# The hash codes of the next head one slot earlier on TensorE and ScalarE, and another order of work on GpSimd

**Trace summary.** The page is one execution under the profiler, slowest core; times in us unless marked ns, Lnnn a source line. Parts: engine busy times, 40 slices in busy tenths (PEclk is TensorE's granted clock), DMA queues, the critical chain, the costliest instruction groups (busy, mean ns, idle before and its releaser), DMA issues.

```text
span 627.0 us, 9235 instructions
## 1 busy us (share of the span) xinstructions
PE 560.7 (89%) x3200; PEld 523.3 (83%) x3200; DVE 367.6 (59%) x631; ACT 335.0 (53%) x683; POOL 240.4 (38%) x220
## 2 busy tenths in 40 slices
PE   2788888888889888887599999999999999999997
PEld 1687777777778777876599999999998999889996
DVE  2477777778788777788697736435402356124450
ACT  1687768778877788886552745454401331223221
POOL 3605474566656545722698000000079653000000
PEclk9999989999999999998799999999999999999999
DMA  8869666555555665411310000000042000100002
GB/s 209 238 170 272 140 141 138 113 113 128 128 104 115 135 140 115 102 26 26 114 47 1 1 0 0 0 0 0 1 177 67 1 1 0 75 27 2 1 1 101
DMA packets 34232, 49.66 MB, mean 79 GB/s; under 512 B 16144, under 2 KB 18448, under 8 KB 34192
## 3 DMA queue, kind: packets, MB, share of 16 engines
q1 hardware_dynamic: 33744, 48.96, 30.9%
q10 hardware_dynamic: 448, 0.20, 0.2%
HBM read 23.93 MB, written 3.19 MB: 43 GB/s over the span
## 4 chain that ended last, share of the span: by engine, by line
PE 79%; DVE 8%; issue 5%; ACT 5%; DMA 1%; SPq 1%; ACTq 0%; POOL 0%; DVEq 0%; POOLq 0%
PE st L555 24%; PE turn L555 15%; PE st L499 8%; PE turn L510 8%; PE o_ps L525 8%; PE o_ps L555 6%; PE m_ps L555 6%; PE m_ps L480 3%; DVE turned_lo L839 2%; DVE wa_hi L864 2%; ACT turned_hi L677 2%; DVE row_min L833 2%; ACT prob L670 1%; PE m_ps L486 1%; ACT xq L660 1%
## 5 line engine op out<-in xcount | busy, mean ns | idle before, releaser
L833 DVE TENSOR_REDUCE row_min<-st 128x1 f32<-128x768 f32 x96 | 91.3, 952 | 60.4 <-PE st L499 60.4
L677 ACT ACTIVATE turned_hi<-turn 128x384 fp32r<-128x384 f32 x192 | 83.8, 487 | 44.6 <-PE turn L510 43.5
L839 DVE TENSOR_TENSOR turned_lo<-turn,turned_hi 128x384 fp32r<-128x384 f32 x192 | 97.6, 549 | 11.2 <-ACT turned_hi L677 11.0
L670 ACT ACTIVATE prob<-st,row_min 128x768 f32<-128x768 f32 x96 | 86.8, 904 | 16.3 <-DVE row_min L833 15.7
L510 PE MATMUL turn<-ident,prob 128*128 128x128 f32 x576 | 82.5, 279 | 5.3 <-DVE turned_lo L839 5.3
L510 PEld LDWEIGHTS turn<-ident,prob 128*128 128x128 f32 x576 | 67.0, 142 | 16.6 <-issue 11.2
L499 PE MATMUL st<-xk,xq 128*128 128x384 f32 x192 | 51.9, 352 | 28.2 <-issue 26.9
L525 PE MATMUL o_ps<-turned_hi,v_pair 128*128 128x384 f32 x192 | 74.2, 386 | 3.0 <-DVE o_sb L848 3.0
L525 PE MATMUL o_ps<-turned_lo,v_pair 128*128 128x384 f32 x192 | 65.4, 341 | 0.0
L499 PEld LDWEIGHTS st<-xk,xq 128*128 128x128 f32 x192 | 34.6, 192 | 33.1 <-issue 32.9
L426 POOL TENSOR_SCALAR x_hi<-x_t 128x384 fp32r<-128x384 f32 x16 | 9.2, 577 | 126.7 <-PE st L555 114.6
(11 more groups left out here) (202 smaller groups left out, 1372.8 us busy)
## 6 DMA issues: line engine op xcount, KB each, us to landing
raw<-in_q_t SPq DMA_DIRECT2D x16, 192.0 KB, 4.5
raw<-in_k_t SPq DMA_DIRECT2D x16, 192.0 KB, 4.9
v_raw<-in_v SPq DMA_DIRECT2D x16, 192.0 KB, 4.9
xk<-part_hi SPq DMA_DIRECT2D x16, 192.0 KB, 3.2
xq<-part_hi SPq DMA_DIRECT2D x16, 192.0 KB, 3.6
yk<-part_hi SPq DMA_DIRECT2D x16, 192.0 KB, 3.9
yq<-part_hi SPq DMA_DIRECT2D x16, 192.0 KB, 4.0
yq<-part_lo SPq DMA_DIRECT2D x16, 192.0 KB, 4.1
```

Source lines behind the costliest of these rows:

```text
L670: act.activation(prob[:, g % T, :].rearrange("p (c k) -> p c k", c=2), st[g % 2][:, :, 0:HALF], ACT.Exp, scale=-1.0, bias=row_min[:, t:t + ...
L677: act.activation(turned_hi[:, u % 3, n * HALF:(n + 1) * HALF], turn[n][:, 0:HALF], ACT.Copy).then_inc(hi_done, 1)
L833: dve.tensor_reduce(row_min[:, g % T:g % T + 1], st[g % 2][:, :, 0:HALF], AX_XY, ALU.min).then_inc(min_done, 1)
L839: dve.tensor_tensor(turned_lo[:, u % 3, cols], turn[n][:, 0:HALF], turned_hi[:, u % 3, cols].bitcast(F32), ALU.subtract).then_inc(lo_done, 1)
```

**Timings so far.**

| | before |
|---|---|
| time, median of 3 (us) | 628.27 |
| profiled execution's own time / span (us) | 628.84 / 627.0 |
| granted TensorE clock, mean | 0.986 |
| TensorE busy | 560.7 us, 89% |
| VectorE busy | 367.6 us, 59% |
| ScalarE busy | 335.0 us, 53% |
| GpSimd busy | 240.4 us, 38% |

**Reference program.**

```python
q_bits = (np.einsum('bhsd,dk->bhsk', q, proj) > 0)
k_bits = (np.einsum('bhsd,dk->bhsk', k, proj) > 0)
q_bucket = np.sum(q_bits * powers, axis=-1)      # 6 bits
k_bucket = np.sum(k_bits * powers, axis=-1)
mask = q_bucket[:, :, :, None] == k_bucket[:, :, None, :]
scores = np.where(mask, scale * np.matmul(q, k.transpose(0, 1, 3, 2)), -1000000000.0)
scores = scores - np.max(scores, axis=-1, keepdims=True)
attn = np.exp(scores)
attn = attn / (np.sum(attn, axis=-1, keepdims=True) + 1e-09)
attn_out = np.matmul(attn, v)
```

**Change tried.** On TensorE the two pick products of the next head go from slots 2 and 4 to slots 1 and 3; its bit products stay in slot 0. On ScalarE `threshold` goes from slot 1 to slot 0, `key_codes` from slots 2 and 4 to 1 and 3, `query_codes` from 3 and 5 to 2 and 4. On GpSimd the splits of q and k (two heads ahead) and of v (one head ahead) stand before the scaling of the output, where they stood behind it.

```diff
--- before.py
+++ after.py
@@ -412,12 +412,12 @@
             split_qk(1)
             split_v(0)
             for h in range(n_heads + 2):
-                if h >= 2:
-                    scale_output(h - 2)
                 if h + 2 < n_heads:
                     split_qk(h + 2)
                 if h + 1 < n_heads:
                     split_v(h + 1)
+                if h >= 2:
+                    scale_output(h - 2)
                 if 0 <= h - FIRST_WEIGHTS < WEIGHT_PARTS:
                     weight_columns(h - FIRST_WEIGHTS)
 
@@ -539,9 +539,9 @@
                 if h + 1 < n_heads:
                     if t == 0:
                         bit_products(h + 1)
-                    if t == 2:
+                    if t == 1:
                         code_product(h + 1, 0)
-                    if t == 4:
+                    if t == 3:
                         code_product(h + 1, 1)
                 if s >= TO_VALUES:
                     values(s - TO_VALUES)
@@ -708,11 +708,11 @@
                 if s < TILES:
                     exponential(s)
                 if h + 1 < n_heads:
-                    if t == 1:
+                    if t == 0:
                         threshold(h + 1)
+                    if t == 1 or t == 3:
+                        key_codes(h + 1, t // 2)
                     if t == 2 or t == 4:
-                        key_codes(h + 1, t // 2 - 1)
-                    if t == 3 or t == 5:
                         query_codes(h + 1, t // 2 - 1)
                 if s == TILES:
                     act.wait_ge(mu_loaded, 32)
```

**Effect.** New time over old: 0.9475, so faster.

| | before | after |
|---|---|---|
| time, median (us) | 630.26 (626.56 to 633.27, 4 runs) | 596.47 (593.71 to 601.48, 4 runs) |
| ratio to before, 95% interval | | 0.9475 (0.9387 to 0.9564) |
| profiled execution's own time / span (us) | 628.84 / 627.0 | 597.7 / 595.9 |
| TensorE busy | 560.7 us, 89% | 556.1 us, 93% |
| VectorE / ScalarE busy (us) | 367.6 / 335.0 | 366.1 / 336.2 |

The kernel is about 5% faster; timed a second time, beside the experiments, the ratio was 0.953 (0.9498 to 0.9562). The forecast was 606 us, with a range of 600 to 613: the gain was larger than forecast.

What follows compares the result with a forecast made beforehand. TensorE was taken to set attention's pace, idle once per head for ScalarE's last query code. 1.68 - 0.2 = 1.5 us in 15 heads, 22 us; 628.3 - 22 = 606 us, 8 times in 10 between 600 and 613.

Steps and rivals of the forecast that it cites:

- main cause: Attention, change of head: TensorE's first scores wait for ScalarE's last query code, 26.9 us in all; moved one slot earlier, the wait vanishes.
- 1.68 us idle, less 0.2 us that comes back, in 15 heads: 22 us: TensorE at each change of head: 1.68 us idle goes, 0.2 stays as transposes wait for VectorE's turned_lo pair; 22 us saved.
- 2.1 to 2.3 us: ScalarE: how much earlier one slot puts the last query code, about where the key code stood, at 202.11.
- GpSimd's new order is neutral: GpSimd in attention: work for 10.21 us of a 17.70 us head, no wait looked at ends with it; no effect.
- VectorE may bind earlier and leave 1 us per head, 613 us: VectorE, nearly gapless from weight part to end of head, may bind earlier; 1 us gain per head left, 613 us.
- a lower clock is the way to lose the gain: Denser TensorE granted about 0.91 clock over 260 us of attention: 22 us lost, 628 us; slower by over 1%: chance 0.02.

**Why the forecast had the direction and the main cause right and the size wrong.**

**The main cause.** TensorE waited once per head for ScalarE's last query code of the next head, 26.9 us in 15 waits in the trace before; after, that wait is gone. Moving only this activation one slot forward in the kernel before took it from 628.2 to 606.0 us; putting only this activation back in the changed kernel took it up to 621.9 us from 597.8. That is shown from both sides. The remaining 8 us came with the earlier threshold, pick products and other codes together with GpSimd's new order. A lower clock in the kernel before is no rival for the main part: its trace has one such fall, which cost two heads 2.0 us together.

**The step "1.68 us idle, less 0.2 us that comes back, in 15 heads: 22 us".** The mechanism was right, and the term was sized too small in both parts. The 1.68 us was read at one change of head; in the heads whose weight cast on VectorE is short the wait is 1.84 us, and the mean is 1.79. The 0.2 us was to come back because the next transposes need VectorE's pair of lower parts. They need only its first operation to begin, and that one, at 0.55 us each, was through at about 203.8 (an estimate from the start at 203.25), before scores started at 203.4 would be at 204.1. After the change the transposes show no such wait, and the shortest head went from 16.55 to 14.65 us, 1.9 us less and not 1.5. The whole chain of codes, moved without GpSimd's order, took the kernel to 603.3 us, 25 us and not 22. (The code was to move by "2.1 to 2.3 us"; the two starts it was read from, 202.11 and 204.47, are 2.36 us apart, which changes nothing in the sum.)

The one activation moved alone gave 22.1 us, the forecast's figure, and that is in part luck. The shortest head fell by 1.3 us and not by 1.5; the rest is that fewer heads were long: 13 heads together were 4.1 us above 13 times the shortest, and 7.6 us before. The 0.20 us that the transposes did wait in that kernel had another cause, two codes in a row that delay ScalarE's `turned_hi`.

**The step "GpSimd's new order is neutral".** This one failed, and it is what put the time outside the range: without the new order the changed kernel took 603.3 us, inside 600 to 613, and with it 597.8 us. That is 5.6 us of the 8 to 10 us that the forecast missed; the term above is 2.7 us of it. The step rested on GpSimd's busy time, 10.21 us in a head of 17.70, and on none of the waits looked at ending with GpSimd. It left out two ways in which GpSimd's order reaches TensorE. The first is through VectorE: in the kernel before, casts that ran beside GpSimd's subtraction took 1.7 to 2.0 us and not 0.42, and TensorE waited 0.5 to 0.8 us for VectorE in each of those six heads. The second is GpSimd's waits for transfers in its fixed order: once the head was 14.7 us, bit products waited up to 3.24 us for its last subtraction. In 13 heads without the new order TensorE waited 3.9 and 3.0 us for that subtraction in two traces, and 4.4 and 6.3 us for VectorE; with the new order 0, and 4.1 and 4.9 us. How the 5.6 us divide between these waits and the lower clock behind the longest one was not separated by a run.

In the kernel before, the new order alone left the time as it was (629.3 beside 628.2 us), so a run of that part by itself would have seemed to confirm the step. The traces show effects that nearly cancel: the six long heads with a long cast, 5.6 us above the shortest, are gone, two more falls of the clock cost about 4 us, and one slow addition of VectorE 0.9 us.

**The step "VectorE may bind earlier and leave 1 us per head, 613 us".** It did not come about as a limit of every head: VectorE is busy 12.73 us of a 14.68 us head, and TensorE 14.53. It did in single heads: three of 13 in the trace after held waits for VectorE of 0.9 to 1.35 us and were 1.1 to 1.5 us above the shortest.

**The step "a lower clock is the way to lose the gain".** The forecast tied it to a denser TensorE, and read it from a stretch with 0.91. The traces show the reverse: in that stretch the fall stands right behind the wait of 1.84 us at the change of head.

```profile
83.50:86.10 2.60, 2.53 (x11) 2.46 (x12) 0.96 (x1) 0.46 (x1) 2.31 (x2) 0.56 1.04 259
```

Its granted clock is 0.56 over 2.6 us, close to the lower of the two levels (1.2 of 2.4 GHz). With GpSimd's order alone the scores behind such a wait took 0.82 us a pair, and 0.58 behind a wait of the same length without the fall. It happened at one change of head in the kernel before, at three with GpSimd's order alone and at one with the last query code put back, each time making two heads about 1 us longer. With the wait removed no head of the changed kernel shows it in either trace. The Trainium skill, TensorE: Matmul & The Clock Gate, section "HAM oscillation — how this bites in real kernels", ties the drop to waits of TensorE between bursts of products. The trace agrees that the fall comes behind a wait, but 14 of the 15 waits of the kernel before, 1.67 to 2.11 us long, had none behind them, so the length of the wait alone does not decide it here.

**The sum.** In medians: 628.2 us before; 606.0 with the last query code moved; 603.3 with the whole chain of codes; 597.8 with GpSimd's order too. The middle step, 2.8 us, is within the scatter of the ratios (0.9628 and 0.9605, each good to 0.006 or 0.007). The heads show more than the medians: the shortest fell by 0.6 us, 9 us over 15 heads, and what 13 heads have above 13 times the shortest rose from 4.1 to about 11 us. So nearly all of the chain's own gain over the one activation was given back in longer heads, where TensorE waited for GpSimd's late split or for VectorE, and the new order regained it.

**What to carry to other kernels.**

A wait that the profile calls "issue" can have a plain owner: look for the operation on another engine that ends just before the stalled one starts (here 0.1 us before), and read its semaphore in the code. When a change shortens a period that repeats, price every engine's whole cycle in its fixed order, waits for transfers included, against the new period: here GpSimd's split came in time for a head of 16.5 us and up to 3.24 us too late for one of 14.7 us. And test a combined change by its parts both alone and taken away, and look at the heads and the clock as well as the time: the part that alone changed the time by nothing was a sixth of this gain.

**What the runs showed of the hardware.**

VectorE's cast of one weight part (128x512, SBUF to SBUF) took between 0.42 and 1.98 us in the kernel before with the same shapes. Timeline of all engines:

```profile
198.09 1.83 POOL L373 TENSOR_TENSOR part_lo<-raw,part_hi 128x768 fp32r<-128x768 f32 x1
...
198.23 1.97 DVE L864 CAST wa_hi<-wa_raw 128x512 fp32r<-128x512 f32 x1
```

And in the kernel after, where no operation of GpSimd runs at that time:

```profile
69.90 0.42 DVE L864 CAST wa_hi<-wa_raw 128x512 fp32r<-128x512 f32 x1
```

The long cast ends at 200.20, 0.28 us after GpSimd's subtraction at 199.92; even a 128x6 addition of VectorE, 0.16 us otherwise, took 1.67 us in the trace after, next to an addition of GpSimd. It works the other way round as well: in the kernel before, a cast that started at 147.76, 0.07 us ahead of GpSimd's subtraction, took 0.42 us, and the subtraction took 2.03 us and not 1.83. The row minima (0.94 to 0.96 us) and the copies out of PSUM (0.52 to 0.55 us) never showed it in any trace. The Trainium skill, SBUF — State Buffer, section "SBUF: two separate sides", calls the port pair that VectorE and GpSimd share an exclusive lock which the first to start holds for its whole instruction; the trace agrees. What the long casts cost shows in the heads: in the kernel before, the six heads with a cast of 1.7 to 2.0 us were 0.8 to 1.1 us longer than the shortest. With only GpSimd's order changed every cast took 0.42 us, and the kernel was still no faster (629.3 beside 628.2 us), as in its trace TensorE's clock fell behind three waits and not behind one: all ten runs had a mean granted clock of 0.984 or less, all runs of the kernel before beside them 0.986 or more.
